# First block's slice order, who makes the weights' low parts, and the turn of the last block

**Trace summary.** The page is one execution under the profiler, slowest core; times in us unless marked ns, Lnnn a source line. Parts: engine busy times, 40 slices in busy tenths (PEclk is TensorE's granted clock), DMA queues, the critical chain, the costliest instruction groups (busy, mean ns, idle before and its releaser), DMA issues.

```text
span 2383.1 us, 54234 instructions
## 1 busy us (share of the span) xinstructions
PE 2351.4 (99%) x20880; PEld 2119.0 (89%) x20880; DVE 1824.3 (77%) x3468; ACT 1162.3 (49%) x2208; POOL 181.9 (8%) x164
## 2 busy tenths in 40 slices
PE   6999999999999999999999999999999999999998
PEld 5898998889899989998998888899989888998987
DVE  6777787777787877877777878778777787787755
ACT  3545454454544454544455444455445454454544
POOL 3300000000010000000000000001000000000110
PEclk9999999999999999999999999999999999999999
DMA  5211111111111111111111111111111111111110
GB/s 133 61 48 29 40 48 31 46 29 42 46 38 39 43 28 46 48 31 46 29 42 46 31 46 32 38 46 48 31 46 29 40 48 31 46 29 42 41 39 19
DMA packets 99901, 99.39 MB, mean 42 GB/s; under 512 B 8736, under 2 KB 86048, under 8 KB 99872
## 3 DMA queue, kind: packets, MB, share of 16 engines
q1 hardware_dynamic: 99856, 98.99, 16.9%
q10 hardware_dynamic: 16, 0.00, 0.0%
HBM read 19.27 MB, written 12.58 MB: 13 GB/s over the span
## 4 chain that ended last, share of the span: by engine, by line
PE 98%; DVE 1%; ACT 0%; issue 0%; DMA 0%; POOL 0%; SPq 0%; ACTq 0%; DVEq 0%
PE hp L400 36%; PE hp L401 18%; PE acc L466 17%; PE acc L471 11%; PE acc L467 9%; PE acc L472 6%; DVE y L815 1%; DMA stage<-in_moe_w_val_dram 0%; PE hp L506 0%; PE hp L507 0%; PE hp L515 0%; DVE hid_t L767 0%; POOL wo L358 0%; DMA moved<-z_parts 0%; SPq L263 0%
## 5 line engine op out<-in xcount | busy, mean ns | idle before, releaser
L400 PE MATMUL hp<-xs,w 64*128 64x512 f32 x5760 | 1407.1, 388 | 13.3 <-DVE hid_t L767 5.5
L401 PE MATMUL hp<-xs,w 64*128 64x512 f32 x5760 | 1406.9, 388 | 0.0
L400 PEld LDWEIGHTS hp<-xs,w 64*128 64x128 f32 x5760 | 1060.0, 185 | 121.5 <-DVE hid_t L767 7.4
L401 PEld LDWEIGHTS hp<-xs,w 64*128 64x128 f32 x5760 | 1060.0, 185 | 23.6
L781 DVE TENSOR_TENSOR lo<-hid_t,hi 128x512 fp32r<-128x512 f32 x896 | 617.1, 689 | 7.8
L625 ACT ACTIVATE act_t<-hp 128x512 f32<-128x512 f32 x384 | 230.0, 599 | 674.0 <-PE hp L400 674.0
L771 DVE TENSOR_TENSOR hid_t<-act_t 128x512 f32<-128x512 f32 x512 | 381.6, 746 | 228.4 <-ACT act_t L628 228.1
L466 PE MATMUL acc<-hi,wo 64*128 64x512 f32 x1792 | 549.5, 386 | 0.0
L467 PE MATMUL acc<-hi,wo 64*128 64x512 f32 x1792 | 549.4, 386 | 0.0
L767 DVE TENSOR_TENSOR hid_t<-hp,act_t 128x512 f32<-128x512 f32 x384 | 265.1, 690 | 246.1 <-ACT act_t L625 237.8
L628 ACT ACTIVATE act_t<-hp 128x512 f32<-128x512 f32 x512 | 302.7, 598 | 297.4 <-PE hp L401 180.0
(11 more groups left out here) (69 smaller groups left out, 1897.8 us busy)
## 6 DMA issues: line engine op xcount, KB each, us to landing
xs<-xs SPq DMA_DIRECT2D x160, 256.0 KB, 3.8
xs<-y_rest SPq DMA_DIRECT2D x128, 128.0 KB, 3.1
out_dram<-stage SPq DMA_DIRECT2D x32, 384.0 KB, 2.6
xin<-in_x_dram SPq DMA_DIRECT2D x30, 384.0 KB, 4.2
moved<-y_parts SPq DMA_DIRECT2D x32, 128.0 KB, 2.2
moved<-z_parts SPq DMA_DIRECT2D x64, 64.0 KB, 2.0
stage<-in_moe_w_out_dram SPq DMA_DIRECT2D x7, 384.0 KB, 5.0
stage<-in_moe_w_in_dram SPq DMA_DIRECT2D x12, 128.0 KB, 3.0
```

What stands on the lines that cost most here:

```text
L400: low = pe.matmul(hp[:, 2 * pair, :], w[lower, wk, c], xs[lower, xk, :], start=s, stop=e)
L401: up = pe.matmul(hp[:, 2 * pair + 1, :], w[upper, wk, c], xs[upper, xk, :], start=s, stop=e)
```

**Timings so far.**

| what | before |
|---|---|
| median of 3 runs (lowest to highest) | 2385.01 us (2384.59 to 2385.89) |
| profiled execution: its time, its span | 2385.3 us, 2383.1 us |
| PE busy | 2351.4 us (99%) |
| DVE, ACT, POOL busy | 1824.3 us (77%), 1162.3 us (49%), 181.9 us (8%) |
| POOL's first low part of a weight, beginning | 8.77 us |
| first tiles' matmuls | begin at 18.71 us, about 0.43 us a pair; waits 1.28 us (swap) and 1.94 us (spread); full pace, about 0.23 us a pair, from 30.43 us |
| DVE 128x512 subtract (low part) | 0.69 us |
| ACT before the rounding at 79.56 us | idle 3.94 us for the DMA of a piece of the second MLP's weights |
| last matmul of the last block ends, then | ACT copy 2374.03 us, DVE adds 2374.70 us, store issued 2380.07 us |

**Computes.**

```python
# x: (4, 4096, 192); weight: (8, 7); w_gate, w_val: (192, 1536); w_out: (1536, 192)
# second: w_in: (192, 2048), w_out: (2048, 192); all float32
w = softmax(weight)                       # over the 7 taps of each of 8 heads
y0[b, s, c] = sum_k w[head(c), k] * x_padded[b, s + k, c]
y1 = (sigmoid(y0 @ w_gate) * (y0 @ w_val)) @ w_out
out = relu(y1 @ moe2_w_in) ** 2 @ moe2_w_out
```

**Modification.** In the first block the 64 rest channels (slice 2) are turned, convolved, rounded and spread first, the main channels after them, and the first two tiles take the slices in the order 0, 2, 1. The low parts of the first MLP's nine weight pieces are made by VectorE instead of GpSimd; GpSimd keeps those of the second MLP. Half of the loads of the first three pieces are issued from ScalarE's queue. The second MLP's pieces are rounded from the eighth tile of the first block to the fifth tile of the second, and SyncE's loads of them stand ahead of y1's crossing. In the last block both partial sums are turned by TensorE as they are, and ScalarE and VectorE put them together out of PSUM into the output tile; the crossing by DMA is gone there.

```diff
+        FIRST_SLICES = (0, 2, 1)
...
-        pieces = [inward1(k, 0, CHUNK) for k in range(3)] + [out_piece(w_out1, wo1, 0)]
+        pieces = [inward1(k, 0, CHUNK) for k in FIRST_SLICES] + [out_piece(w_out1, wo1, 0)]
...
+        def low_of(n):
+
+            if n < PIECES1:
+                return w1_lo, split_upto[n]
+            return w2_lo, split_upto[n] - split_upto[PIECES1 - 1]
...
-        FIRST_AT = {1: [4], 2: [5], 3: [6], 5: list(range(SECOND_HALF + 1, PIECES1))}
-        SECOND_AT = {t: [n for n in range(PIECES1, len(pieces)) if (n - PIECES1) * 3 // 4 == t] for t in range(8)}
+        FIRST_AT = {1: [4], 2: [5], 3: [6], 4: [7], 6: [8]}
+        SECOND_AT0 = {T1 - 5 + n: [PIECES1 + n] for n in range(5)}
+        SECOND_AT1 = {n: [PIECES1 + 5 + n] for n in range(len(pieces) - PIECES1 - 5)}
...
-                    sp.wait_ge(w_lo, split_upto[n - STAGES])
-                for src, p0, p1 in pieces[n][0]:
-                    s = stage[p0:p1, n % STAGES, :]
-                    if pieces[n][1] is None:
-                        s = s.rearrange("p (t d) -> p t d", d=D)
-                    else:
-                        s = s[:, 0:pieces[n][1]]
-                    sp.dma_start(s, src).then_inc(stage_loaded[n % STAGES], 16)
+                    sp.wait_ge(*low_of(n - STAGES))
+                for src, p0, p1 in pieces[n][0][:1] if n < 3 else pieces[n][0]:
+                    sp.dma_start(stage_of(n, p0, p1), src).then_inc(stage_loaded[n % STAGES], 16)
+
+            def swap_x0(j):
+                xs = x0_home(j).bitcast(F32)
+                sp.wait_ge(x0_lo, 2 * j + (2 if isinstance(j, int) and j == 0 else 1))
+                sp.dma_start(xs[lower, 2:4, :], xs[upper, 0:2, :]).then_inc(x0_swapped, 16)
+                sp.dma_start(xs[upper, 2:4, :], xs[lower, 0:2, :]).then_inc(x0_swapped, 16)
             def spread_x0(j):
                 xs = x0_home(j).bitcast(F32)
-                sp.wait_ge(x0_lo, 2 * j + 1)
-                sp.dma_start(xs[lower, 2:4, :], xs[upper, 0:2, :]).then_inc(x0_swapped, 16)
-                sp.dma_start(xs[upper, 2:4, :], xs[lower, 0:2, :]).then_inc(x0_swapped, 16)
-                sp.wait_ge(x0_lo, 2 * j + 2)
+                sp.wait_ge(x0_lo, 2 * j + (1 if isinstance(j, int) and j == 0 else 2))
...
             load_x(1)
             spread_x0(0)
             load_x(2)
-            for n in range(FIRST, PIECES1 + STAGES):
+            swap_x0(0)
+            for n in range(FIRST, PIECES1 + 7):
                 load_piece(n)
+            swap_x0(1)
             spread_x0(1)
+            for n in range(PIECES1 + 7, len(pieces)):
...
             cross_y1(0)
-            for n in range(PIECES1 + STAGES, len(pieces)):
-                load_piece(n)
             spread_x1(0)
...
-            for n in range(len(pieces)):
+            for n in range(PIECES1, len(pieces)):
...
-                xs = x0_home(0)
-                pe.wait_ge(x0_lo, 1)
-                pe.wait_ge(w_lo, split_upto[0])
-                for t in range(2):
-                    into(t, w1, xs, columns(t), [0])
-                for t in range(2):
-                    if t == 0:
-                        pe.wait_ge(x0_swapped, 32)
-                        pe.wait_ge(w_lo, split_upto[1])
-                    into(t, w1, xs, columns(t), [1])
-                    if t == 0:
-                        pe.wait_ge(x0_spread, 64)
-                        pe.wait_ge(w_lo, split_upto[2])
-                    low, up = into(t, w1, xs, columns(t), [2])
-                    low.then_inc(gate_ready, 1)
-                    up.then_inc(val_ready, 1)
+                pe.wait_ge(x0_lo, 2)
+                for part in range(3):
+                    if part:
+                        pe.wait_ge(*((x0_swapped, 32) if FIRST_SLICES[part] == 1 else (x0_spread, 64)))
+                    pe.wait_ge(*low_of(part))
+                    for t in range(2):
+                        low, up = into(t, w1, x0_home(0), columns(t), FIRST_SLICES, part)
+                        if part == 2:
+                            low.then_inc(gate_ready, 1)
+                            up.then_inc(val_ready, 1)
...
+            def turn_last(j):
+
+
+                pe.wait_ge(relu_done, T2 * NB)
+                for n, v in enumerate((z_parts, z)):
+                    a, b = hp[:, 2 * n, :], hp[:, 2 * n + 1, :]
+                    pe.wait_ge(z_added, 2 * j + n + 1)
+                    pe.sem_inc(turn_begun, 1)
+                    for c in range(B):
+                        to = slice(c * R, (c + 1) * R)
+                        pe.transpose(a[:, to], v[lower, columns(c)], ident[lower, lower])
+                        mm = pe.transpose(b[:, to], v[upper, columns(c)], ident[upper, upper])
+                    mm.then_inc(turned, 1)
...
                 pe.wait_ge(x_loaded, 32 * (j + 1))
                 pe.sem_inc(turn_begun, 1)
+                for g in range(B // 2):
+                    mm = pe.transpose(acc[:, 2 * j + 1, columns(g)],
+                                      xin_rest[:, 2 * g:2 * g + 2, :].rearrange("p h d -> p (h d)"), ident[:])
+                mm.then_inc(x_turned, 1)
                 for n in range(B):
-                    pe.transpose(acc[:, 2 * j, columns(n)], xin_main[:, n, :], ident[:])
-                for g in range(B // 2):
-                    mm = pe.transpose(acc[:, 2 * j + 1, columns(g)], xin_rest[:, 2 * g:2 * g + 2, :].rearrange("p h d -> p (h d)"), ident[:])
+                    mm = pe.transpose(acc[:, 2 * j, columns(n)], xin_main[:, n, :], ident[:])
                 mm.then_inc(x_turned, 1)
...
+            def turn_copy_last(j):
+                act.wait_ge(o_room, 16 * (j + 1))
+                act.wait_ge(turned, 2 * j + 1)
+                act.copy(o_sb[:, :, P:D], turned_half(0)).then_inc(turn_copied, 1)
+                act.wait_ge(turned, 2 * j + 2)
+                act.copy(o_sb[:, :, 0:R], turned_half(2)).then_inc(turn_copied, 1)
...
-                    if t == 8:
-                        if prev:
-                            x1_round(j - 1)
-                        else:
-                            x0_round(j + 1)
+                    if t == 8 and prev:
+                        x1_round(j - 1)
+                    if t == 10 and prev is None:
+                        x0_round(j + 1)
...
+            for n in range(3):
+                src, p0, p1 = pieces[n][0][1]
+                act.dma_start(stage_of(n, p0, p1), src).then_inc(stage_loaded[n % STAGES], 16)
             xT_copy(0)
-            for n in range(3):
+            piece_hi(0)
+            act.wait_ge(conv_step, K)
+            x0_rest_high()
+            for n in range(1, 3):
                 piece_hi(n)
-            x0_round(0)
+            act.wait_ge(conv_step, TAPS)
+            x0_high(0)
             xT_copy(1)
             for n in range(3, FIRST):
                 piece_hi(n)
-            gated(0, None, pieces_at=FIRST_AT)
-            gated(1, (1, 0), pieces_at=SECOND_AT)
+            gated(0, None, pieces_at={**FIRST_AT, **SECOND_AT0})
+            gated(1, (1, 0), pieces_at=SECOND_AT1)
...
+            def piece_lo(n):
+                for k, (a, b, h, l) in enumerate(pieces[n][2]):
+                    dve.wait_ge(w_hi, split_upto[n] - len(pieces[n][2]) + k + 1)
+                    dve.tensor_tensor(l, staged(n, a, b), h.bitcast(F32), ALU.subtract).then_inc(w1_lo, 1)
...
             def first_conv():
                 dve.wait_ge(xT_copied, 1)
                 for k in range(K):
-                    tap(0, 0, k, k)
+                    tap(0, 1, k, k)
                 dve.wait_ge(xT_copied, 2)
                 for k in range(K):
-                    tap(0, 1, k, K + k)
-                    if k == 1:
-                        x0_low(0)
-                x0_rest_low(0)
+                    tap(0, 0, k, K + k)
+                    if k == 0:
+                        x0_rest_low(0, 1)
+                piece_lo(0)
+                x0_low(0, 2)
...
+            def turn_add_last(j):
+                dve.wait_ge(turned, 2 * j + 1)
+                dve.wait_ge(turn_copied, 4 * j + 1)
+                dve.tensor_tensor(o_sb[:, :, P:D], turned_half(1), o_sb[:, :, P:D], ALU.add).then_inc(o_last, 1)
+                dve.wait_ge(turned, 2 * j + 2)
+                dve.tensor_copy(o_sb[:, :, R:P], turned_half(3)).then_inc(o_last, 1)
...
-                        if t < K:
-                            conv_tap(j + 1, t)
-                        if t == K:
+                        if 2 <= t < K + 2:
+                            conv_tap(j + 1, t - 2)
+                        if t == K + 2:
                             keep_halo(j + 1)
+                        if t == 10:
+                            x0_low(j + 1)
+                            x0_rest_low(j + 1)
...
+                    for n in FIRST_AT.get(t, ()) if prev is None else ():
+                        piece_lo(n)
...
             keep_halo(0)
+            for n in range(1, FIRST):
```

(96 more changed lines are left out.)

27 lines of the change are left out of this document (11 added, 16 removed).

**Outcome.** Change in run time: -0.62%.

The changed kernel takes 2370.34 us (median of 6 runs, 2369.42 to 2371.16), against 2385.16 us (6 runs, 2384.59 to 2385.89) for the kernel before on the same chip: 14.8 us less, ratio 0.9938 with a 95% interval of 0.9928 to 0.9949. The profiled execution took 2370.31 us with a span of 2368.2 us, 14.9 us less span than before.

What follows compares the result with a forecast made beforehand. TensorE was taken as busy 99% of the span, so only its waits in the first two blocks and the tail could give time: 8.5 + 4 + 2.4 = 14.9 us, giving 2370.1 us; expected 2370, between 2366 and 2376 us.

Steps and rivals of the forecast that it cites:

- 8.5 us at the start: First block: faster taps and earlier first tiles start the fifth tile 9.3 us earlier, 8.5 us kept at the eighth.
- 4 us in the second block: Second block: loading and rounding weight pieces in the first block removes ScalarE's 3.94 us wait, about 4 us back.
- 2.4 us in the tail: Tail: crossing (1.99 us), its add (0.42) and second turn (0.5) leave the path; 2.4 us less.
- TensorE's waits for copies (1.3 and 1.9 us): First tiles: both waits go, with low parts on VectorE and rest channels' copy and spread ahead of the main taps.
- VectorE as the limit for tiles 2 to 6: First block: VectorE needs about 3.3 us a tile for product, low part and taps, against TensorE's 3.17.
- a gain of 9.3 us at the fifth tile: First block: fifth tile starts at about 29.5 us instead of 38.76; 8.5 us of the gain kept at the eighth.
- the rival that TensorE's pace would stay at 0.43 us a pair: Tiles 2 to 6: VectorE's low parts leave gaps, some 65 pairs cost 13 us more, about 2383 us; slower 0.02.

**Why the prediction was right.**

The forecast was 2370 us with a range of 2366 to 2376, from three terms (8.5 us at the start, 4 us in the second block, 2.4 us in the tail); measured were 2370.34 us, and each term can be found in the runs.

**The main cause**, the largest of three, is that GpSimd's subtracts no longer hold up VectorE's convolution taps in the first block. With only the low parts of the first weights given back to GpSimd the kernel took 2375.46 us, 5.1 us more than the changed one; with five useless GpSimd adds beside the taps, one every 1.18 us, it took 2373.2 us, and exactly five taps were stretched, to 1.14 to 1.18 us. The order of the slices and the second load queue, which look like the heart of the change, are worth nothing measurable once this is done: main channels first took 2370.66 us, one queue 2369.89 us, against 2370.34 us. The parts don't add up from runs alone, though: at the first block's fifth tile the changed kernel is 8.46 us earlier than the old one, the low parts given back cost 5.28 us of it, and the order taken back 0.24 us. The rest comes from several edits together and was not split; the low parts moved to VectorE with nothing else changed was not run.

**The start, forecast as 8.5 us less.** Measured at the eighth tile: 50.71 - 42.26 = 8.45 us. The first matmul was forecast at about 17.5 us and came at 17.24 us; the first two tiles were to end at about 24 us and ended at 24.38 us. Two steps of the reasoning were wrong. The forecast gave the order of the slices a share in removing TensorE's waits for copies (1.3 and 1.9 us); with the main channels first such waits come back (2.01 and 0.41 us), but TensorE starts 2.9 us earlier and ends the two tiles at the same time, 24.32 us. And the forecast had VectorE as the limit for tiles 2 to 6, at 3.3 us a tile. VectorE, never idle there, needed 3.13 and 3.20 us from product to product in its fullest tiles and 2.25 us in one without a piece, TensorE 3.17 us, and between 27.5 and 40 us TensorE has no gap. The fifth tile began at 30.44 us and not at the forecast 29.5 us, because TensorE came that late by its own work; then nothing was lost behind it. The forecast had a gain of 9.3 us at the fifth tile, of which 0.8 us would be lost by the eighth; measured was a gain of 8.3 us (38.76 - 30.44) that stays. The two errors cancel, and the sum was luckier than its reasoning.

**The second block, forecast as 4 us less.** The stall of ScalarE for a piece of weights loaded too late is gone, and with the new schedule of these pieces put alone into the old kernel the second block's first eight tiles took 24.76 instead of 29.35 us: 4.6 us in the traces. Its median fell by 2.5 us (2384.23 to 2381.75 us), an unsure number. The term was sized a little low, as TensorE's slow stretch at a granted clock of 0.62 behind the hole of 2.74 us went too. What no term held is a new wait: x0 of the second block is rounded two tiles later than before, its six copies land at 57.98 us, and TensorE stands for 0.85 us; from the first block's last sigmoid to the second's first 5.40 us pass instead of 4.31. That takes back 1.1 us. Rounding one tile earlier and loading one weight piece behind the copies removes it (4.31 us, 2368.92 us); either edit alone does not.

**The tail, forecast as 2.4 us less.** From the copy behind the last matmul to the store are 3.33 us instead of 6.04, 2.7 us, and the same 3.33 us with the new tail alone put into the old kernel.

The sum: 8.45 - 1.09 + 4.63 + 2.71 = 14.7 us, with 0.2 us between, of the 14.9 us of the spans. That the forecast sum was 14.9 us too is partly luck: the second block gave 3.5 us net instead of 4 and the tail 0.3 us more than forecast. The range was wide on the slow side for the rival that TensorE's pace would stay at 0.43 us a pair behind gaps in tiles 2 to 6. The gaps did not come, so the rival's condition did not arise. It was not idle fear, though: when the main channels came first and TensorE was kept busy before, it stood for 3.35 us in the first tiles, the pairs behind the wait ran at the 0.50 clock and the kernel took 2373.63 us.

**What to carry to other kernels.**

Count GpSimd's element-wise operations as blocks of time on VectorE too: each convolution tap on VectorE that met one was held until it was over, so giving VectorE the work outright (0.95 us for 128x768) can be much cheaper than leaving it to a GpSimd that looks idle (2.1 us, and up to 1.4 us lost on the tap beside it). Where each engine works in program order, look at what stands ahead of an urgent transfer in the issuing queue as well as at when its data is ready: of the two edits that closed the hole in block 1 neither helped alone. And a start-up in which TensorE is idle and then slow may hide what a better order of the copies is worth; the one run on it points that way and doesn't show the size.

**What the runs showed of the hardware.**

- VectorE and GpSimd kept each other out for whole operations. A tap or a subtract of VectorE with its inputs in SBUF that met a GpSimd operation ended 0.28 to 0.56 us behind its end: 0.50 us became 1.92 us beside a 1.80 us subtract and 1.15 us beside a 1.19 us add, 0.76 us became 2.19 us beside a subtract of 1.97 us. The length is not a factor, and not exactly GpSimd's either: in the changed kernel a 0.68 us subtract with both inputs in SBUF took 1.59 us beside a GpSimd subtract of 1.29 us.

```profile
40.79 1.29 POOL L383 TENSOR_TENSOR w<-stage,w 128x512 fp32r<-128x512 f32 x1 [37.38 <-ACT w L624]
```

```profile
41.04 1.59 DVE L826 TENSOR_TENSOR lo<-hid_t,hi 128x512 fp32r<-128x512 f32 x1
```

- A VectorE product with one input in PSUM was not held: in the kernel before it took its usual 0.69 us from 31.95 us on, wholly beside a GpSimd subtract that lasted from 31.50 to 33.35 us.
- TensorE's first pairs start at 0.42 us each and go to 0.23 us at a time that differs between executions of the same code. In four kernels that are the same up to there, with the first matmul at 17.24 to 17.52 us, the change came at about 20.3, 21.5, 21.6 and 23.1 us, and the first sigmoid at 22.54, 23.07, 23.08 and 23.71 us. The granted clock in the profile reads 1.00 all through these windows, although the same pace of 0.42 us stands beside a granted clock of 0.50 (the 1.2 GHz level) in the run with the main channels first and TensorE kept busy, where it had stood from 21.00 to 24.35 us. With 38 matmuls of the identity ahead the pace was 0.23 us from the first pair on. That this makes the runs' times more even is not shown: their scatter was 0.35 us with these matmuls and 1.74 us in the changed kernel, but 0.48 and 0.47 us in two kernels without them.
